# Loading the LayerNorm's factor column behind the fourth pair, and splitting the third pair's scaling between VectorE and GpSimd

## What was changed

The load of `g_col` is issued right behind the three loads of pair 3 and ahead of those of pair 4, on the same queue. VectorE scales both halves of pair 2's q, between the masking of pair 1's scores and pair 1's states; GpSimd scales only pair 2's k, and from pair 3 on does as before. GpSimd's waits that order the increments of the two counters move accordingly: it waits for the earlier scalings of k before pair 2, and for those of q before pair 3.

```diff
             for it in range(1, NIT):
                 load_heads(it)
+                if it == RB:
+                    with nc.allow_non_contiguous_dma(reason="gain: 4 bytes a row"):
+                        sp.dma_start(g_col[:, :], g_ln.rearrange("(k p) -> p k", p=P)).then_inc(s_gcol, 16)
             for f in range(2):
                 load_w(f)
-            with nc.allow_non_contiguous_dma(reason="gain: 4 bytes a row"):
-                sp.dma_start(g_col[:, :], g_ln.rearrange("(k p) -> p k", p=P)).then_inc(s_gcol, 16)
             for f in range(2, NF):
                 load_w(f)
...
             def scale_pair(n):
                 for g in range(2):
-                    for which in "kq":
+                    for which in "kq"[0:1 if n == 2 else 2]:
+                        if g == 0 and (n, which) in ((2, "k"), (3, "q")):
+                            pool.wait_ge(s_scaled[which], 2 * n)
                         if n == 2 and g == 0:
-                            pool.wait_ge(s_scaled[which], 2 * n)
-                        if n == 2 and (g, which) == (0, "k"):
                             pool.wait_ge(s_tab_rest, 16)
...
                 apply_causal(it, 0)
                 if it < NIT - 1:
                     apply_causal(it, 1)
+                if it == 1:
+                    for g in range(2):
+                        scale_rows(dve, 2, "q", g)
                 states(it)
```

## The computation

```python
# 1. retention: B=2, H=8, S=768, D=64
state = gamma * state + k[t] (outer) v[t];   y[t] = scale * q[t] @ state
# 2. LayerNorm over 512 columns with factor g_ln, and an MLP 512 -> 2048 -> 512, added to its input
xn = (x - mu) / sqrt(var + 1e-6) * g_ln
x  = x + relu(xn @ w_ch1) @ w_ch2
# 3. four attention experts of 64 columns, causal softmax, the two best per row by a gate
out += weight[e] * (softmax(q_e @ k_e.T) @ v_e @ wo_e)
```

## Where the time went without the edit

| | before |
|---|---|
| median of 3 runs | 474.35 us |
| the profiled execution | 474.35 us, span 472.6 us |
| TensorE matmul busy | 455.6 us, 96% |
| TensorE weight load busy | 394.4 us, 83% |
| VectorE busy | 268.8 us, 57% |
| ScalarE busy | 149.6 us, 32% |
| GpSimd busy | 153.6 us, 32% |
| mean granted TensorE clock | 0.994 |

### One profiled run, no edit

The page is one execution under the profiler, slowest core; times in us unless marked ns, Lnnn a source line. Parts: engine busy times, 40 slices in busy tenths (PEclk is TensorE's granted clock), DMA queues, the critical chain, the costliest instruction groups (busy, mean ns, idle before and its releaser), DMA issues.

```text
span 472.6 us, 7436 instructions
## 1 busy us (share of the span) xinstructions
PE 455.6 (96%) x2762; PEld 394.4 (83%) x2762; DVE 268.8 (57%) x599; ACT 149.6 (32%) x343; POOL 153.6 (32%) x190
## 2 busy tenths in 40 slices
PE   8899799999999999999999999999999899998995
PEld 7799688888888888888888888888999899997784
DVE  4555651177414478742265785144438889888823
ACT  2344331111113111111131111132435777777723
POOL 1464419999900000000002000000402667666700
PEclk9999999999999999999999999999999999999999
DMA  7988404444200000000031000000155444442033
GB/s 168 252 192 183 132 1 133 135 133 135 67 1 0 1 0 0 0 0 0 0 79 34 0 1 0 0 2 0 24 129 122 117 121 107 99 104 56 1 118 149
DMA packets 65793, 33.04 MB, mean 70 GB/s; under 512 B 47585, under 2 KB 61921, under 8 KB 65761
## 3 DMA queue, kind: packets, MB, share of 16 engines
q1 hardware_dynamic: 64960, 32.43, 26.6%
q10 hardware_dynamic: 800, 0.20, 0.2%
HBM read 20.03 MB, written 3.15 MB: 49 GB/s over the span
## 4 chain that ended last, share of the span: by engine, by line
PE 82%; DVE 5%; SPq 3%; DMA 3%; ACT 3%; issue 2%; POOL 1%; POOLq 0%; ACTq 0%; DVEq 0%
PE ps L726 28%; PE ps L735 28%; PE ps L810 5%; PE ps L861 4%; PE ps L782 3%; PE ps L829 3%; PE ps L844 2%; PE ps L888 2%; PE ps L623 2%; PE ps L636 2%; DVE a L1441 2%; PE ps L643 1%; DMA raw_q<-in_q 1%; DMA g_col<-in_moe_g_ln 1%; SPq L445 1%
## 5 line engine op out<-in xcount | busy, mean ns | idle before, releaser
L1295 DVE SCALAR_TENSOR_TENSOR h_t_lo<-ps,h_t_hi 128x512 fp32r<-128x512 f32 x48 | 33.2, 692 | 125.6 <-ACT h_t_hi L1011 125.6
L1011 ACT ACTIVATE h_t_hi<-ps 128x512 fp32r<-128x512 f32 x48 | 28.8, 599 | 216.2 <-PE ps L726 216.2
L726 PE MATMUL ps<-xn_t_hi,w_hi 128*128 128x512 f32 x192 | 74.8, 390 | 0.3 <-DVE xn_t_lo L1255 0.3
L726 PE MATMUL ps<-xn_t_lo,w_hi 128*128 128x512 f32 x192 | 74.7, 389 | 0.0
L726 PE MATMUL ps<-xn_t_hi,w_lo 128*128 128x512 f32 x192 | 74.7, 389 | 0.0
L735 PE MATMUL ps<-w_hi,h_t_lo 128*128 128x512 f32 x192 | 74.7, 389 | 0.0
L735 PE MATMUL ps<-w_hi,h_t_hi 128*128 128x512 f32 x192 | 74.7, 389 | 0.0
L735 PE MATMUL ps<-w_lo,h_t_hi 128*128 128x512 f32 x192 | 74.7, 389 | 0.0
L574 POOL TENSOR_SCALAR a<-a,inv_den,weight 128x768 f32<-128x768 f32 (+5 forms) x48 | 34.0, 718 | 50.3 <-DVE inv_den L1461 49.9
L726 PEld LDWEIGHTS ps<-xn_t_hi,w_hi 128*128 128x128 f32 x192 | 36.1, 188 | 8.2 <-issue 0.5
L735 PEld LDWEIGHTS ps<-w_lo,h_t_hi 128*128 128x128 f32 x192 | 36.1, 188 | 7.6
(11 more groups left out here) (146 smaller groups left out, 889.6 us busy)
## 6 DMA issues: line engine op xcount, KB each, us to landing
raw_w<-in_moe_w_ch SPq DMA_DIRECT2D x32, 256.0 KB, 2.9
k_twice_hi<-pj_hi SPq DMA_DIRECT2D x32, 96.0 KB, 2.2
k_twice_lo<-pj_lo SPq DMA_DIRECT2D x32, 96.0 KB, 2.2
out_y<-out_sb SPq DMA_DIRECT2D x12, 256.0 KB, 2.0
raw_k<-in_k SPq DMA_DIRECT2D x7, 384.0 KB, 4.4
raw_q<-in_q SPq DMA_DIRECT2D x7, 384.0 KB, 5.0
raw_v<-in_v SPq DMA_DIRECT2D x7, 384.0 KB, 3.9
q_both<-pj_hi SPq DMA_DIRECT2D x16, 96.0 KB, 2.1
```

The lines of the kernel that those rows point to most:

```text
L726: mm = pe.matmul(ps[:, f % 2, :], w1[a_][:, f, kk, :], xn_t[b_][:, kk, :], start=(kk == 0 and p_ == 0), stop=(kk == KT - 1 and p_ == 2))
L1011: act.activation(h_t["hi"][:, f % 2, :], ps[:, f % 2, :], ACT.Relu).then_inc(s_hhi, 1)
L1295: dve.scalar_tensor_tensor(h_t["lo"][:, f % 2, :], ps[:, f % 2, :], 0.0, f32(h_t["hi"][:, f % 2, :]), ALU.max, ALU.subtract).then_inc(s_hl ...
```

## Measured

Run time went down by 1.3%.

The kernel after takes 468.14 us (median of six, 467.95 to 469.32); before, six executions gave 474.63 us (472.94 to 475.5). The ratio is 0.9872 with a 95% interval of 0.9851 to 0.9893: 1.3% faster. The forecast of 468.6 us (466.8 to 471.2) holds it.

What follows compares the result with a forecast made beforehand. The prediction took TensorE to bound the kernel, so only its gaps could be won: 3.3 + 1.4 + 1.3 - 0.3 = 5.7 us. It forecast 468.6 us, with a range of 466.8 to 471.2 us.

Steps and rivals of the forecast that it cites:

- The gap at the last pair: End of the retention: with the column loaded early, nearly all of TensorE's 3.38 us idle time goes; 3.3 us gained.
- The clock behind it: Behind the last pair's gap: TensorE keeps full clock instead of 0.61 for 3.5 us; about 1.4 us gained.
- The third pair: Pair 2 in the retention: VectorE scales q, so the last transposes begin at about 19.5 us, 1.3 us earlier.
- The column's cost ahead of pair 4: Load queue before pair 4: the column's 512 small pieces may use up about 1 us of slack; 0.3 us taken off.
- The feared outcome: Pairs 4 and 5 arrive late, TensorE waits some 4 us in each, about 477 us; slower by over 0.5%: 0.02.

Runs made afterwards that it cites:

- the kernel with a gap of 3.45 us: Kernel before with VectorE scaling pair 2's q, column late, and two tiny ScalarE copies between first_hi and the last pair's copies; 472.31 us.
- both fillers: Kernel before with 30 or 3 unused transposes on TensorE ahead of the last pair's scores; 473.62 us (before 475.13) and 474.4 us (before 474.24).

## Looking back

### Why the prediction was right, term by term

The main cause of the gain is the late factor column: 512 numbers of 4 bytes, queued behind 1 MB of weights. ScalarE's first_hi, which multiplies the LayerNorm's centred rows by it, waited 6.00 us for it, and behind first_hi in the same program stood the copies for the last pair's scores. Loading it early took TensorE's idle 3.38 us and the low clock behind it away (the last scores started 52.40 - 20.16 = 32.24 us behind pair 2's instead of 35.49); with the column alone moved, the kernel took 470.0 us against 475.13 us (ratio 0.990).

- **The gap at the last pair, forecast 3.3 us.** Right: 3.25 us between the scores of pair 2 and of the last pair. ScalarE now waits 0.24 us for VectorE's centred rows, and the last scores follow the transposes at once. The forecast had first_hi begin at about 49 us; it began at 46.72, with no effect on the sum.
- **The clock behind it, forecast 1.4 us.** The mechanism was right, and the net gain was half of it. With 30 unused transposes keeping TensorE at work in the gap, at an unchanged start of the last scores, the stretch from them to the MLP took 8.59 us instead of 10.15: the fall was worth 1.56 us. (The forecast priced 3.5 us at a mean clock of 0.61; by half microseconds the low level lasted from about 57.6 to 61.0, past the end of that window.) But only 0.79 arrived. The other 0.77 went into something the prediction left out: VectorE's four low parts of the normalised rows now stand in front of the last masking and states while GpSimd splits the MLP's first weights into high and low parts; one of the four takes 1.49 us instead of 0.47, and TensorE waits 0.39 us for the masking and starts the last outputs later. With GpSimd's splits held back until the four are done, the stretch took 8.60 us and the kernel 467.02 us; with two of the four moved behind the masking instead, 8.60 us and 467.41.
- **The third pair, forecast 1.3 us.** Right for the profiled execution: 1.26 us. With the scaling put behind the states instead of ahead of them, pair 2's scores started at 21.46 us instead of 20.16, so the early slot on VectorE is what counts. The term is not the same in each execution: with GpSimd doing all the scaling and q landing 1.1 us sooner, pair 2's scores started at 20.21 as well; with VectorE scaling q, but q landing only at 18.74, they started at 20.81. What the change buys here depends on when the loads land.
- **The column's cost ahead of pair 4, forecast 0.3 us.** Too high: none was found. GpSimd ended pair 4's scaling at 29.67 and TensorE took it up at 31.45, so 1.78 us of slack were left with the column in the queue, where the forecast had about 1 us for it to use up. Loaded four times over in the same place, the column left pair 4's scores at 33.02 us (32.96 with one), and the kernel took 467.75 us. Two pairs later in the queue it was 467.76. The feared outcome, pairs 4 and 5 arriving late and a time of 477 us, had nothing under it.

The sum by stretches is 1.26 + 3.25 + (1.56 - 0.77) = 5.3 us, against 5.7 forecast; the starts of the MLP and of the last output copy are 5.20 and 5.24 us sooner. The medians differ by 6.5. So it is partly luck that the forecast time lies within 0.5 us of the measured one: the change did 0.5 us less than the sum, and 1.3 us came from what the sum does not hold. The last store accounts for 1.16 us between the two profiles. Another part is the clock. Of 48 executions of the kernel before that were run beside the experiments, 23 had a mean clock of 0.988 to 0.992 and a median of 476.36 us, and 25 one of 0.993 to 0.995 and 473.86 us, while the six of the kernel after all had 0.999 or 1.000. The profiled execution of before (0.994) belongs to the cheaper half, with the low level for about 3.4 us; in the kernel with a gap of 3.45 us it lasted 6.8 us and the mean was 0.992. The dearer half probably had the longer fall, but it has no trace that would show it. The mean clock alone can't settle it, because it also counts the end, where TensorE has nothing left to do: in the profile of before it is at the lower level from about 470.6 to 472.6. How much of the remainder is the clock and how much the last store stays open.

### What to carry to other kernels

A tiny load that an in-order engine waits for belongs early in the queue: look for what stands behind that wait in the engine's program, and price the clock's fall behind the gap with the gap. Here 512 small pieces cost the stream nothing measurable. When a wait goes, look at which engines now run side by side that did not before: half of the clock's gain went into VectorE and GpSimd meeting, and one semaphore wait on GpSimd, which had time, brought it back.

### What the runs showed of the hardware

- 48 bytes more per partition in front of the tiles that head loads write to brought the DMA rate down from 268 to 218 GB/s between 12 and 16 us, and cost 2.7 us in all (470.49 against 467.75 us, the same kernel with the tile at the end, on another chip; 467.76 us on the same chip with one column, two pairs later, and no shift). Most of its packets are under 512 B (49168 of 67376). That it is the alignment of the destination was not tried apart from this shift.
- TensorE stood idle ahead of the last scores for 3.29 us in one profile, and the granted clock stayed up; with 3.36, 3.38 and 3.45 us it fell to the lower level, for about 3.4, 3.4 and 6.8 us. Once it fell, the stretch from the last scores to the MLP took 9.93, 10.15 and 11.14 us in three profiles against 8.59 without a fall, so the price was 1.3 to 2.6 us. The dearest was the one where the low level lasted twice as long.
- Beside GpSimd's splits the four low parts of VectorE, alike in shape, took between 0.47 and 1.49 us (median 0.75); without them 0.47 to 0.48. Before the change they ran beside the end of the same splits and took up to 0.90 us (2.09 us for the four, against 1.66 with the splits held back).
- The time from the start of the last output copy to the end of the span was 3.2 us in ten profiles and 4.2 to 4.5 in four (before, the column alone, and both fillers), with the same code there. What makes the difference is open. It put 1.16 us between the spans of before and after that the change did not make.
